# Layer norm's centring and mean of squares as two fp32r passes each, on split halves

**Profiler page.** How to read it: one execution, slowest core, us unless ns; L and a number is a source line. 1 busy time by engine, 2 the same in 40 slices (tenths; PEclk the granted TensorE clock), 3 DMA queues, 4 the chain that set the end, 5 groups by cost and what they waited for, 6 DMA issues and landing times.

```text
span 510.7 us, 6386 instructions
## 1 busy us (share of the span) xinstructions
PE 463.8 (91%) x2486; PEld 412.2 (81%) x2486; DVE 254.0 (50%) x441; ACT 197.6 (39%) x410; POOL 103.9 (20%) x89
## 2 busy tenths in 40 slices
PE   4928568899999999999999999999999999999997
PEld 4807257788799799898799799898799799889996
DVE  1492674746643365746643365746643365642100
ACT  3564256435521434435521334435521334541111
POOL 3246326432000011432000011422000011540000
PEclk9967698899999999999999999999999999999999
DMA  7743321100000400100000400200000000000000
GB/s 194 180 155 116 114 62 28 44 1 0 16 1 0 104 1 1 58 1 0 16 2 1 102 1 1 58 1 0 17 0 2 15 1 0 16 1 15 2 15 16
DMA packets 16355, 17.34 MB, mean 34 GB/s; under 512 B 9727, under 2 KB 13763, under 8 KB 16325
## 3 DMA queue, kind: packets, MB, share of 16 engines
q1 hardware_dynamic: 16325, 16.93, 11.7%
HBM read 14.70 MB, written 2.23 MB: 33 GB/s over the span
## 4 chain that ended last, share of the span: by engine, by line
PE 81%; DVE 8%; ACT 6%; issue 2%; POOL 2%; DMA 1%; SPq 0%; ACTq 0%; DVEq 0%
PE spatial L833 40%; PE front L833 20%; PE hidden L833 20%; DVE early L656 3%; DMA stream<-qT 1%; POOL v_lo L274 1%; DVE early L668 1%; DVE stream L689 1%; ACT early L366 1%; ACT vn L435 1%; DVE early L667 1%; ACT h_hi L413 0%; ACT u_hi L403 0%; DVE stream L658 0%; DVE stream L693 0%
## 5 line engine op out<-in xcount | busy, mean ns | idle before, releaser
L833 PE MATMUL spatial<-w_hi,v_hi 128*128 128x362 f32 (+1 forms) x384 | 134.6, 350 | 4.1 <-POOL v_lo L274 4.0
L833 PE MATMUL spatial<-w_lo,v_hi 128*128 128x362 f32 (+1 forms) x384 | 126.3, 329 | 0.0
L833 PE MATMUL spatial<-w_hi,v_lo 128*128 128x362 f32 (+1 forms) x384 | 126.0, 328 | 0.0
L833 PEld LDWEIGHTS spatial<-w_hi,v_hi 128*128 128x128 f32 x384 | 72.8, 190 | 13.3 <-POOL v_lo L274 6.6
L833 PEld LDWEIGHTS spatial<-w_lo,v_hi 128*128 128x128 f32 x384 | 72.9, 190 | 3.0
L833 PEld LDWEIGHTS spatial<-w_hi,v_lo 128*128 128x128 f32 x384 | 72.6, 189 | 0.0
L753 DVE TENSOR_TENSOR late<-spatial,late 128x362 f32<-128x362 f32 (+1 forms) x48 | 25.2, 533 | 69.2 <-ACT late L459 60.7
L254 POOL TENSOR_TENSOR u_lo<-stream,u_hi 128x362 fp32r<-128x362 f32 (+1 forms) x12 | 11.2, 936 | 220.6 <-ACT u_hi L403 220.6
L274 POOL TENSOR_TENSOR v_lo<-vn,v_hi 128x512 fp32r<-128x512 f32 x32 | 41.1, 1285 | 60.6 <-ACT v_hi L450 60.6
L459 ACT ACTIVATE late<-hidden 128x362 f32<-128x362 f32 (+1 forms) x48 | 22.7, 474 | 68.8 <-PE hidden L833 68.7
L732 DVE BATCH_NORM_STATS2 bst<-vn 128x6 f32<-128x512 f32 x36 | 24.9, 693 | 33.0 <-ACT vn L435 33.0
(11 more groups left out here) (159 smaller groups left out, 843.8 us busy)
## 6 DMA issues: line engine op xcount, KB each, us to landing
late<-wT SPq DMA_DIRECT2D x8, 544.0 KB, 3.6
early<-kT SPq DMA_DIRECT2D x4, 544.0 KB, 4.2
stream<-qT SPq DMA_DIRECT2D x4, 544.0 KB, 4.0
v_sb<-vN SPq DMA_DIRECT2D x8, 256.0 KB, 4.8
out<-late SPq DMA_DIRECT2D x8, 181.0 KB, 1.9
ds_sb<-dft_s SPq DMA_DIRECT2D x1, 1164.5 KB
out<-late SPq DMA_DIRECT2D x4, 182.0 KB, 1.9
late<-wT SPq DMA_DIRECT2D x2, 272.0 KB, 3.9
```

The source lines that it names most:

```text
L833: return nc.tensor.matmul(out, lhsT, rhs, start=start, stop=stop)
```

**Old kernel.**

| | before |
|---|---|
| median of 3 runs | 512.08 us (512.06 to 512.86) |
| span of the profiled execution | 510.7 us |
| TensorE busy | 463.8 us (91%) |
| VectorE busy | 254.0 us (50%) |
| ScalarE busy | 197.6 us (39%) |
| GpSimd busy | 103.9 us (20%) |
| chain that ended last | TensorE 81%, VectorE 8%, ScalarE 6% |
| TensorE waited for the low half of u | 4.3 us, 2 times (both in batch 0) |
| centring, fp32, batches 1 to 3 | 18 records of 467 ns |
| mean of squares, fp32, batches 1 to 3 | 18 records of 468 ns |

**Reference program.**

```python
# batch 4, heads 4, seq 1088, head_dim 32 -> d_model 128; all float32
x = linear_attention(q, k, v)                # phi(k)^T v, phi(q) @ kv / (phi(q) @ z)
# first mixer
mixed = real(fft(fft(x, axis=1), axis=2))
u   = x + mixed
mu  = mean(u, -1)
var = mean((u - mu) ** 2, -1)                # <- the two means of the change
un  = (u - mu) / sqrt(var + 1e-6)
x1  = u + relu(un @ w_ch1) @ w_ch2           # 128 -> 512 -> 128
# second mixer
h = relu(x1 @ w_in); u2, v2 = halves(h)      # 128 -> 2 x 512
v_n = layer_norm(v2)
out = (u2 * (w_spatial @ v_n + b)) @ w_out   # w_spatial 1088 x 1088
```

**Modification.** Centring reads both halves of u against `cen_r`, an fp32r copy of `cen_sb`; the mean of squares reads two halves of the squares against `avg`, now fp32r. The high half of the squares is made by ScalarE behind each square, the low half by VectorE. The halves of u have three buffers and are made for all three chunks ahead of the centring. The order of ScalarE, VectorE and TensorE around it changes with them, as does `w_rest_of(NT - 2)` against `u_rest(0, 2)` on GpSimd. The program is also built with a dynamic DMA scratch of 1024.

```diff
-        avg = sb("avg", [P, P])
+        avg = sb("avg", [P, P], F32R)
+        cen_r = sb("cen_r", [P, P], F32R)
+        sq_part = [sb(f"sq_{x}", [P, CW], F32R) for x in ("hi", "lo")]
-        u_part = [sb(f"u_{x}", [P, CW], F32R) for x in ("hi", "lo")]
+        u_part = [sb(f"u_{x}", [P, NC, CW], F32R) for x in ("hi", "lo")]
...
 # GpSimd, batch 0
             u_rest(0, 0)
             u_rest(0, 1)
+            u_rest(0, 2)
             w_rest_of(NT - 2)
-            u_rest(0, 2)
...
 # ScalarE, square
                 act.activation(sq[:, c, 0:tn], stat_bank(b, c, 0)[:, 0:tn], ACT.Square).then_inc(squared, 1)
+                if i:
+                    act.wait_ge(var_done, i)
+                act.wait_ge(squared, i + 1)
+                act.activation(sq_part[0][:, 0:tn], sq[:, c, 0:tn], ACT.Copy).then_inc(sq_rounded, 1)
 # ScalarE, u_round
-                if i:
-                    act.wait_ge(h1_done, K1 * i)
-                act.activation(u_part[0][:, 0:tn], stream[:, t0:t0 + tn], ACT.Copy).then_inc(u_rounded, 1)
+                if b:
+                    act.wait_ge(h1_done, K1 * (i - NC + 1))
+                act.activation(u_part[0][:, c, 0:tn], stream[:, t0:t0 + tn], ACT.Copy).then_inc(u_rounded, 1)
 # ScalarE, body
                     u_round(b, 0)
+                    u_round(b, 1)
+                    u_round(b, 2)
                     square(b, 0)
+                    square(b, 1)
+                    deviation(b, 0)
+                    square(b, 2)
+                    deviation(b, 1)
                     if b:
-                        deviation(b, 0)
-                        square(b, 1)
-                    else:
-                        square(b, 1)
-                        deviation(b, 0)
-                    if b:
-                        deviation(b, 1)
-                        square(b, 2)
                         deviation(b, 2)
-                    else:
-                        square(b, 2)
-                        deviation(b, 1)
...
-                        if c + 1 < NC:
-                            u_round(b, c + 1)
 # VectorE
+            def sq_rest(b, c):
+                i = b * NC + c
+                tn = CHUNKS[c][1]
+                dve.wait_ge(sq_rounded, i + 1)
+                nc.vector.tensor_tensor(sq_part[1][:, 0:tn], sq[:, c, 0:tn], sq_part[0][:, 0:tn].bitcast(F32),
+                                        ALU.subtract).then_inc(sq_split, 1)
...
                 if front:
+                    sq_rest(b, 0)
+                    sq_rest(b, 1)
+                    sq_rest(b, 2)
                     inverse(b, 0)
 # TensorE, center_u
-                if c < 2:
-                    pe.wait_ge(u_done, 2 * b + c + 1)
+                pe.wait_ge(u_split, i + 1)
+                if i == 0:
+                    pe.wait_ge(cen_rounded, 1)
                 if c and b:
                     pe.wait_ge(squared, i)
-                mm(stat_bank(b, c, 0)[:, 0:tn], cen_sb[:], stream[:, t0:t0 + tn], True, True).then_inc(centered, 1)
+                ps = stat_bank(b, c, 0)[:, 0:tn]
+                mm(ps, cen_r[:], u_part[0][:, c, 0:tn], True, False)
+                mm(ps, cen_r[:], u_part[1][:, c, 0:tn], False, True).then_inc(centered, 1)
 # TensorE, variance
-                pe.wait_ge(squared, i + 1)
+                pe.wait_ge(sq_split, i + 1)
                 if b and c:
                     pe.wait_ge(std_done, i)
-                mm(stat_bank(b, c, 1)[:, 0:tn], avg[:], sq[:, c, 0:tn], True, True).then_inc(var_done, 1)
+                ps = stat_bank(b, c, 1)[:, 0:tn]
+                mm(ps, avg[:], sq_part[0][:, 0:tn], True, False)
+                mm(ps, avg[:], sq_part[1][:, 0:tn], False, True).then_inc(var_done, 1)
 # TensorE, body, batches 1 to 3
                     center_u(b, 0)
                     mix(2, 1, 0, 1)
-                    variance(b, 0)
                     center_u(b, 1)
                     mix(2, 1, 1, 3)
+                    variance(b, 0)
+                    center_u(b, 2)
+                    mix(2, 1, 3, 4)
                     variance(b, 1)
-                    center_u(b, 2)
-                    mix(2, 1, 3, 5)
+                    mix(2, 1, 4, 5)
                     variance(b, 2)
```

More of the change, by code:

```diff
@@ L22 @@
 CW = 364
+SCRATCH = 1024
 HS = S // 2
@@ L111, in mixer_kernel @@
             raw_split u_rounded u_split h1_done h1_rounded h1_split h1_used x1_done x2_rounded x2_split v_proj v_relu
-            stats_done std_v vn_done v_rounded v_ready s_done u_proj u_relu gate_done out_done out_copied stored
+            stats_done std_v vn_done v_rounded v_ready s_done u_proj u_relu gate_done out_done out_copied stored cen_rounded sq_rounded sq_split
             dve_chain"""
@@ L120, in mixer_kernel @@
          h1_used, x1_done, x2_rounded, x2_split, v_proj, v_relu, stats_done, std_v, vn_done, v_rounded, v_ready,
-         s_done, u_proj, u_relu, gate_done, out_done, out_copied, stored, dve_chain) = [sems[n] for n in names.split()]
+         s_done, u_proj, u_relu, gate_done, out_done, out_copied, stored, cen_rounded,
+         sq_rounded, sq_split, dve_chain) = [sems[n] for n in names.split()]
         ld_w = [ld_w0, ld_w1]
@@ L225, in _ @@
             pool.memset(w_nd[:], 0.0).then_inc(setup, 1)
-            pool.memset(avg[:], 1.0 / DM).then_inc(setup, 1)
+            pool.memset(avg[:].bitcast(F32), 1.0 / DM).then_inc(setup, 1)
             pool.memset(eps[:], EPS).then_inc(setup, 1)
@@ L253, in u_rest @@
                 pool.wait_ge(u_rounded, i + 1)
-                pool.tensor_tensor(u_part[1][:, 0:tn], stream[:, t0:t0 + tn], u_part[0][:, 0:tn].bitcast(F32),
+                pool.tensor_tensor(u_part[1][:, c, 0:tn], stream[:, t0:t0 + tn], u_part[0][:, c, 0:tn].bitcast(F32),
                                    ALU.subtract).then_inc(u_split, 1)
@@ L505, in body @@
                         act.wait_ge(w1_proj, 1)
+                        act.activation(cen_r[:], cen_sb[:], ACT.Copy).then_inc(cen_rounded, 1)
                         act.activation(w1_sb[0][:], SP[0][:, :], ACT.Copy).then_inc(w1_rounded, 1)
@@ L971, in up @@
                 three(hidden_bank(b, k)[:, 0:tn], [w[:, k * P:(k + 1) * P] for w in w1_sb],
-                      [u[:, 0:tn] for u in u_part]).then_inc(h1_done, 1)
+                      [u[:, c, 0:tn] for u in u_part]).then_inc(h1_done, 1)
             def down(b, c, k):
@@ L1245 @@
     }
-    nc = bacc.Bacc("TRN2", target_bir_lowering=False, num_devices=1)
+    nc = bacc.Bacc("TRN2", target_bir_lowering=False, num_devices=1, dynamic_dma_scratch_size=SCRATCH)
     args = [nc.dram_tensor(n, a.shape, mybir.dt.from_np(a.dtype), kind="ExternalInput").ap()
```

**Estimate beforehand.** TensorE was taken as the bound at the end of the front in batches 1 to 3. Sum: 512.1 + 5.5 (three batches) - 2.5 (batch 0) + 1.5 (clock) = 516.6 us; range 512.8 to 521.5.

**Outcome.** Run time went up by 1.6%.

The changed kernel took 521.48 us (median of 4 runs, 520.22 to 522.08), against 512.47 us (512.06 to 514.54) for the kernel before in the same comparison: ratio 1.0165, 95% interval 1.0136 to 1.0195. It is slower by 9.0 us; 4.5 us were forecast. The profiled execution took 520.22 us, with a span of 518.2 us against 510.7 us before.

The account below looks back on a forecast made before the run.

Parts of the forecast that it names:

- The hole of 2.3 us a batch: Before the first centring of batches 1 to 3: waiting for both halves of u starts it near 172.35, not 170.08 us.
- About 1.8 us a batch, 5.5 us for three: Batches 1 to 3: the "down" matmul starts near 180.9 instead of 179.24 us, TensorE's saving already counted.
- Five microseconds of TensorE work are given back: Batches 1 to 3: eighteen fp32 products of about 0.61 us, replaced at 0.33 us each, save about 5 us.
- Batch 0 gives back 2.5 us: Batch 0: waits for the low half of u disappear, partly hidden by ScalarE's weight rounding and VectorE's queue; -2.5 us.
- 1.5 us for a falling clock: Batches 1 to 3: the clock may drop after the 2.3 us hole; 1.5 us added in all.
- The way to the other side: Other engines keep up, filler covers the holes, only 5 us and batch 0's gain remain: about 508.5 us; faster 0.13.

**Why the prediction was too small.**

The loss was forecast as 4.5 us and measured as 9.0 us. The step that failed is the gain in batch 0, taken as 2.5 us and measured as nothing; the way of the loss in batches 1 to 3 was right, and its size 0.7 us too small.

**The main cause.** The kernel is slower because the first centring of batches 1 to 3 now waits for both halves of u, which ScalarE and GpSimd can make only after the gate that TensorE has just finished. TensorE, which was dense there, stands still for 2.13 us a batch, and in some batches its clock falls to half behind the hole, which costs about 1.5 us more. Adding that wait alone to the kernel before, with every product left in fp32, took it from 512.58 to 522.2 us, as much as the whole change (512.47 to 521.48 us). Taking the wait out of the changed kernel, by rounding u ahead of the gate, brought it to 514.15 us against 513.0 us for the kernel before (ratio 1.0015, 0.9991 to 1.004), with all fp32r products in place.

**"The hole of 2.3 us a batch": right.** It measured 2.13 us, named by the trace as a wait for GpSimd's subtraction. The chain was read from where the old kernel made its first halves, which no product behind it had needed so early.

**"About 1.8 us a batch, 5.5 us for three": right in mechanism, slightly small.** The period of a batch grew by 2.02 and 2.10 us, about 6.2 us in three. The first "down" product of batch 1 (the MLP's second layer) was expected at 180.9 and came at 181.20 us, against 179.24 us before. The forecast's own times give 1.66 us a batch, not 1.8, and 5.0 us for three.

**"Five microseconds of TensorE work are given back": the price of a product was right, the sum too large, and none of it became time.** At full rate an fp32 centring and the pass behind it took 0.78 us before, and two fp32r passes with the pass behind them take 0.50 us: 0.28 us saved a product, as forecast. But the busy time of TensorE fell by 3.1 us in the whole changed kernel, low clock included. With the hole removed (u rounded ahead of the gate), the stretch from centring to "down" of batch 2 took 8.86 us against 9.16 us before. The busy time in it fell by 1.17 us (8.65 to 7.48 us), 3.5 us in three batches. One reason shows in the traces: the pass behind a wait starts the next only 0.27 us later (176.60 to 176.87), not 0.16 us, and the changed order has more waits. The idle time rose by 0.87 us: squares are rounded on ScalarE, subtracted on VectorE, and the third rounding waits for the second mean. Windows of the kernel with u rounded early and of the kernel before (columns as above):

```profile
286.78:295.64 8.86, 7.48 (x42) 6.31 (x41) 5.07 (x7) 5.54 (x12) 0.00 (x0) 1.00 0.53 123
```

```profile
285.11:294.27 9.16, 8.65 (x41) 6.67 (x40) 3.79 (x4) 4.88 (x10) 0.96 (x1) 1.00 0.52 119
```

The rest of the batch was 0.69 us longer (106.53 against 105.84 us), of which 0.4 us is the output projection waiting for a gate that VectorE now does later; the other 0.3 us was not placed. So even without the hole the cheaper products bring nothing: 115.4 against 115.0 us a batch. The Trainium skill, "FP8 and Floating Point Precision", section "TensorE Precision Notes", says that true FP32 makes four passes through the array. The spacings agree: about 0.61 us for one fp32 product, 0.16 us for one fp32r pass.

**"Batch 0 gives back 2.5 us": wrong, and the larger part of the miss.** The term rested on TensorE's waits for the low half of u, 4.3 us in the kernel before, which the change removes. With the change in batch 0 alone the kernel took 512.78 against 513.0 us (ratio 0.9987, 0.997 to 1.0003). Those waits between chunks did go, but the time did not: they covered other waits. Waits of TensorE in batch 0, first of the kernel before and then of the changed one (us in total, times, longest):

```profile
PE spatial L833 <- DVE stream L693: 5.8, 2, 3.2
PE front L833 <- POOL u_lo L254: 4.3, 2, 2.2
PE hidden L833 <- DVE h_lo L714: 1.3, 2, 0.7
```

```profile
PE spatial L846 <- POOL u_lo L258: 7.6, 2, 6.3
PE hidden L846 <- DVE h_lo L724: 5.6, 5, 2.2
```

The 4.3 us that left the u line came up again on the line of the hidden layer's low half, which grew by 4.3 us. The third chunk shows how, in the timeline of the changed kernel:

```profile
77.04 2.24 ACT L325 ACTIVATE w_tb<-late 1x1088 fp32r<-1x1088 f32 x2
...
79.31 0.83 ACT L421 ACTIVATE h_hi<-front 128x362 fp32r<-128x362 f32 x2
...
79.96 0.96 DVE L724 SCALAR_TENSOR_TENSOR h_lo<-front,h_hi 128x362 fp32r<-128x362 f32 x2
80.54 0.43 PE L846 MATMUL hidden<-h_hi,w_hi 128*128 128x362 f32 x1 [2.20 <-DVE h_lo L724]
```

TensorE has the chunk's "up" products early, but ScalarE rounds the bias row in its queue first, so the "down" product waits 2.20 us, where in the kernel before the "up" product had waited 2.18 us. The prediction said that this rounding hides part of the gain; in this chunk it hides all of it. In the first two chunks the new waits for the hidden layer's low half are 0.90 and 0.94 us. TensorE's waits ahead of batch 0's centrings grew as well, from 5.8 us for u itself to 7.6 us for its low half. Making the first of those low halves earlier, ahead of a weight tile, changed nothing either: the first wait went from 6.33 to 4.11 us, the second from 1.24 to 3.52 us, and the kernel took 513.48 us against 512.58 us, ratio 1.0007 (0.9985 to 1.0029).

**"1.5 us for a falling clock": right in kind, and in the profiled execution right in size.** There the clock fell behind one hole of three (0.50 from 408 to 410 us) and cost 1.4 us (10.35 against 8.91 us from centring to "down"). That it came out so is in part luck, since the number of falls varies. In the kernel with the wait alone, and in the one with the mean of squares undone, it fell behind two of three, at 1.4 to 1.6 us each. With u rounded early, with the centring back in fp32, or with the change in batch 0 alone, none of which has the hole, it stayed at 1.00 in all three batches. The Trainium skill, "TensorE: Matmul & The Clock Gate", section "HAM oscillation — how this bites in real kernels", tells how waits between groups of matmuls make the array's clock fall again and again. The traces here agree that the fall comes behind a wait; but one hole of 2.13 us is followed by it and another of the same length is not.

**The sum.** Three batches 6.2 us, clock 1.4 us, batch 0 about 0: the profiled spans differ by 7.5 us. The medians differ by 9.0 us; the other three runs of the changed kernel have spans of 519.1 to 520.1 us, and where their 0.9 to 1.9 us more lie was not traced. A further fall of the clock would fit the one with a mean granted clock of 0.957; the other two have 0.964, as the traced one has. Against the forecast of 4.5 us that makes 2.5 us for batch 0, 0.7 us for the three batches, and about 1.5 us by which the median lies above the traced execution.

**The way to the other side** (the other engines keep up, filler covers the holes, 508.5 us) did not come about: the program issues the filler behind the first centring in TensorE's queue, so that it could not cover a wait in front of it. Its figure was off too: 5 us and 2.5 us less than 512.1 us are 504.6 us, not 508.5 us.

**What to carry to other kernels.**

A cheaper product whose operands must first be split is worth its saving only where the split is ready when the product's turn comes. Follow the chain of its inputs to the last thing the other engines must do before it, and put the splitting ahead of the work that waits for TensorE's newest result. A wait that is named in a profile may stand in front of others of the same length: before counting it as a gain, look at which queue the next instruction would wait for. And on an engine that is dense on both sides, price a hole at its length plus, some of the time, what the clock does behind it.

**What the runs showed of the hardware.**

A hole of 2.1 to 2.2 us at full clock was enough for the granted clock to fall to 0.50 behind it in five of nine batches traced (one of three in the changed kernel, two of three in each of two others), for 1.4 to 1.6 us each. A wait of 1.23 us in front of the second centring, with the first back in fp32, was followed by no fall in three batches. What decides between a fall and none behind equal holes is open.

The clock also fell behind batch 0, in all eight traces, after a wait of about 2.4 us in front of the first spatial product, and stayed low for about 3 us in some and 6 us in others: 0.50 from 92 to 95 us in the kernel before, from 90 to 96 us in the changed one. From that product to TensorE's next wait it took 25.15 to 25.36 us in four of the traces and 26.62 to 26.70 us in the other four, and kernels with the same batch 0 stand in both groups. So single executions differ by about 1.4 us there, which matters for a change of a few microseconds.

VectorE's additions with two operands in SBUF slow down while GpSimd subtracts: with u rounded early the last pair of additions that make u took 1.49 us in batch 1 (1.48 us in batches 2 and 3) beside 0.95 us of GpSimd's, and the same pair took 0.79 us in the kernel before, where GpSimd was idle. In batch 0 such a pair took 3.07 us, in the kernel before and in the changed one, beside GpSimd's 2.50 to 2.72 us for a weight tile. The Trainium skill, "GPSIMD Engine Reference", section "1. Specifications", says that GpSimd's SBUF interfaces are shared with VectorE and that VectorE instructions with two SBUF inputs contend for them; the trace agrees. So moving the split earlier is not free: it delayed a gate.
